# Score and maximum matmuls of a head in two blocks of three key tiles, with the cluster work of a pair moved a head earlier

## The diff under test

TensorE leaves the float32r matmuls twice a head: after key tile 0 for the clusters (in even heads) and three value products of the head before, and after key tile 3 for the denominators and three products of this head, with the turn of the maxima behind them. Each key tile has two maxima, one behind each half of its scores; tiles 4 and 5 carry the first four of the head after next. The turned maxima lie in banks 3 and 7 and are copied by two instructions. The clusters of a pair, their maximum and the first subtraction stand in an even head, the rest of that chain and the turned rows in the odd head behind it. Rounding, squares and normalisation move to other places of the same loops.

```diff
-        ps_max = [psum[:, 3 + i, 0:HALF] for i in range(NM)]
-        ps_m = psum[0:1, 3:5, 0:HALF]
+        ps_max = [psum[:, 4 - i, 0:HALF] for i in range(NM)]
+
+        ROW = 2 * P
+        ps_m = [psum[0:1, 3, 0:ROW], psum[0:1, 7, 0:S - ROW]]
         ps_cluster = psum[:, 7, 0:2 * TG]
...
+                if h == -1:
+                    below_max(1)
                 if h % 2 == 1 and pairs and G > 0:
-                    below_max(G)
+                    ranked(G)
                 if live(h):
                     add(h, 1)
                 if h % 2 == 1 and pairs and G > 0:
-                    ranked(G)
+                    below_first(G)
                 if h % 2 == 0 and pairs and h >= -2:
                     rest(G, 0)
                 if live(h):
@@ -616,10 +620,10 @@
                     add(h, 3)
                 if h == 13:
                     add_squares(0, 2)
-                if h % 2 == 1 and pairs and G > 0:
-                    below_first(G)
                 if live(h):
                     add(h, 4)
+                if h % 2 == 0 and 2 <= (h + 4) // 2 < NPAIR and h >= 0:
+                    below_max((h + 4) // 2)
                 if h == 13:
...
-                s.activation(q2[h // 2 % 2][0:1, h % 2, :].rearrange("o (e q) -> o e q", e=2), ps_m,
-                             ACT.Copy).then_inc(m_copied, 1)
+                for e in range(2):
+                    s.activation(q2[h // 2 % 2][0:1, h % 2, ROW * e:S if e else ROW], ps_m[e],
+                                 ACT.Copy).then_inc(m_copied, 1)
...
-                        for n in {0: (0,), 1: (1, 2), 2: (3,), 3: (4,), 5: (5,)}.get(kt, ()):
+                        for n in {0: (0, 1, 2), 3: (3, 4)}.get(kt, ()):
                             round_heads(G, n)
-                    if kt == 4 and live(h + 1):
-                        copy_m(h + 1)
-                    if odd and kt == 5:
-                        one_hot(G)
-                    if h == 9 and kt > 2:
-                        square(0, kt - 3)
-                        if kt == 5:
-                            square(0, 3)
+                    if h % 2 and 1 <= (h + 1) // 2 < NPAIR and kt == 0:
+                        round_heads((h + 1) // 2, 5)
                     if h == 14 and kt == 3:
                         root(0)
-                    if h == 15 and kt < 2:
-                        round_x(0, 2 * kt)
-                        round_x(0, 2 * kt + 1)
+                    if odd and h > 0 and kt == 3:
+                        one_hot(G)
+                    if kt == 3 and live(h + 1):
+                        copy_m(h + 1)
+                    if h == -1 and kt == 5:
+                        one_hot(1)
+                    if h in (11, 13) and kt == 0:
+                        square(0, h - 11)
+                        square(0, h - 10)
+                    if h == 15 and kt in (2, 3):
+                        round_x(0, 2 * kt - 4)
+                        round_x(0, 2 * kt - 3)
                     if h == BH - 1 and kt in (1, 3):
...
                 if h == BH - 1:
-                    add_last(1)
-                    rest_of_wi(0, 0, 0, IN1)
-                    add_last(2)
-                for w in range(2, U):
-                    if live(h + 1):
-                        take_max(h + 1, w)
-                    if rows and w == 4:
-                        turn_rows(GR)
-                    if odd and GO > 1 and w == 4:
-                        cluster_max(GO)
-                    if h == 14 and w == 10:
-                        mean_squares(0, psum[:, 7, G_TOK - 4:G_TOK])
-                if live(h + 1):
-                    join_max(h + 1)
-                if odd:
-                    first_max(GO)
-                if h == 14:
-                    reciprocal_rms(0)
-                if live(h - 1):
-                    finish(h - 1)
-                if h == 14:
                     dve.wait_ge(rr_wide, 1)
                     dve.wait_ge(par_in, 3 * DMA)
                     for c in range(DT):
                         normalise(0, c, psum[:, 7, :])
+                    add_last(1)
+                    rest_of_wi(0, 0, 0, IN1)
+                    add_last(2)
+                for w in range(4, U):
+                    if live(h + 1):
+                        take_max(h + 1, w)
+                    if h % 2 == 0 and 2 < (h + 4) // 2 < NPAIR and w == 5:
+                        cluster_max((h + 4) // 2)
+                    if odd and h > 0 and w == 8:
+                        first_max(GO)
+                if live(h + 1):
+                    join_max(h + 1)
+                if h == 14:
+                    mean_squares(0, psum[:, 7, G_TOK - 4:G_TOK])
+                if h == 0:
+                    cluster_max(2)
+                if h == -1:
+                    first_max(1)
+                if live(h - 1):
+                    finish(h - 1)
+                if h == 14:
+                    reciprocal_rms(0)
+                if odd and h > 0:
+                    turn_rows(GO)
                 if live(h + 2):
-                    take_max(h + 2, 0)
-                    take_max(h + 2, 1)
+                    for w in range(4):
+                        take_max(h + 2, w)
+                        if h == -1 and w == 1:
+                            turn_rows(1)
...
-                    pe.wait_ge(m_copied, h + 1)
+                    pe.wait_ge(m_copied, 2 * (h + 1))
...
+                if w == 1:
+
+                    wait(pe, m_copied, 2 * h - 1)
                 if w == 0:
...
-                    wait(pe, m_copied, h)
...
-                pe.wait_ge(cl_dve, 4 * min((h + 2) // 2, NPAIR - 2) + 1)
+                pe.wait_ge(cl_dve, 4 * min((h + 3) // 2, NPAIR - 2) + 1)
...
+                wait(pe, rden_set, 4 * (h - 2) + 1)
+                if h == 1:
+                    pe.wait_ge(cl_dve, 4 + 1)
                 for j in range(KT):
-                    last = t.matmul(ps_m[:, j // 3, P * (j % 3):P * (j % 3) + P], m_row[:, j:j + 1], ident_r[:],
-                                    start=True, stop=True)
+                    to = ps_m[j // 2 > 0][:, P * (j % 2 if j < 2 else j - 2):][:, 0:P]
+                    last = t.matmul(to, m_row[:, j:j + 1], ident_r[:], start=True, stop=True)
...
-                wait(pe, rden_set, 4 * (2 * G - 5) + 1)
+                wait(pe, rden_set, 4 * (2 * G - 6) + 1)
...
+            MAX_AT = ((4, 5), (6, 7), (8, 9), (10, 11), (0, 1), (2, 3))
+            MAX_AT_FIRST = ((2, 3, 4), (5, 6, 7), (8, 9), (10, 11), (), (0, 1))
+
             def slot(h, kt):
 
-                first = {0: 2, 1: 5, 2: 8, 3: 10}.get(kt)
-                top = live(h + 1) and first is not None
-                if kt == 5:
-
-                    if h == FIRST:
-                        first_clusters()
-                        pe.wait_ge(const_dve, N_CONST_DVE)
-                        pe.wait_ge(still_set, 1)
-                        for n in range(5):
-                            keep_running(G_TOK)
-                    elif h % 2 == 0 and (h + 4) // 2 < NPAIR:
+
+                of = h + (2 if kt > 3 else 1)
+                some = MAX_AT_FIRST[kt] if of == 1 else MAX_AT[kt]
+                if not live(of):
+                    some = ()
+                if (h, kt) == (FIRST, 5):
+                    first_clusters()
+                    pe.wait_ge(const_dve, N_CONST_DVE)
+                    pe.wait_ge(still_set, 1)
+                    for n in range(5):
+                        keep_running(G_TOK)
+                if (h, kt) == (-2, 3):
+                    cluster(1)
+                    for n in range(17):
+                        keep_running(G_TOK)
+                if live(h):
+                    scores(h, kt, 0)
+                for w in some[:1]:
+                    maxima(of, w)
+                if live(h):
+                    scores(h, kt, 1)
+                for w in some[1:]:
+                    maxima(of, w)
+
+                if kt == 0 and live(h - 1):
+                    if h % 2 == 0 and (h + 4) // 2 < NPAIR:
                         cluster((h + 4) // 2)
-                    if h == -2:
-                        for n in range(17):
-                            keep_running(G_TOK)
-                    if h == 14:
+                    for j in range(3, KT):
+                        pv(h - 1, j)
+                    if h == BH - 1:
                         pe.wait_ge(rden_set, 4 * 13 + 1)
                         widen_rr(0, 7)
-                    if live(h + 2):
-                        maxima(h + 2, 0)
-
-                ahead = top and kt != 2 and (h, kt) != (0, 0)
-                if ahead:
-                    maxima(h + 1, first)
-                if live(h):
-                    scores(h, kt, 0)
-                if top:
-                    maxima(h + 1, first + ahead)
-                if kt == 5 and live(h + 2):
-                    maxima(h + 2, 1)
-                if live(h):
-                    scores(h, kt, 1)
```

(25 more changed lines are left out.)

## What the kernel has to compute

```python
q_assign = argmax(q_n @ c_n.T)          # and k_assign, 16 clusters
mask = q_assign[:, None] == k_assign[None, :]
scores = where(mask, scale * q @ k.T, -1e9)
attn = exp(scores - max(scores)); attn /= sum(attn) + 1e-9
x = attn @ v
rms = sqrt(mean(x * x) + 1e-6); xn = x / rms * rms_g
x = (silu(xn @ w_gate) * (xn @ w_val)) @ w_out
out = (s * relu(x @ w_in) ** 2 + b) @ w2_out
```

## Baseline

| | |
|---|---|
| time, median of 3 | 774.75 us (773.98 to 774.95) |
| profiled execution, own time | 774.53 us |
| its span | 772.9 us |
| TensorE busy | 756.5 us, 98% |
| VectorE busy | 586.1 us, 76% |
| ScalarE busy | 382.5 us, 49% |
| GpSimd busy | 206.1 us, 27%; 165.55 us of the 193 us from 52 to 245 us |
| granted TensorE clock | 0.999 of full |
| starts of two score matmuls in a row | 170.75 us and 170.92 us |
| starts of `denominators` of three heads | 161.17, 174.37 and 186.83 us |

### Profiler output for the unedited kernel

One profiled execution on the slowest core, in us unless ns is written; L12 is line 12 of the kernel. 1 busy time (PEld: TensorE's weight loads), 2 busy tenths in 40 slices (PEclk: granted clock), 3 DMA queues, 4 the chain that ended last, 5 costly groups with the idle time before them and its releaser, 6 DMA issues. The chain is left out here.

```text
span 772.9 us, 10945 instructions
## 1 busy us (share of the span) xinstructions
PE 756.5 (98%) x3677; PEld 584.5 (76%) x3677; DVE 586.1 (76%) x918; ACT 382.5 (49%) x628; POOL 206.1 (27%) x151
## 2 busy tenths in 40 slices
PE   6899999999999999999999999999999999999998
PEld 4666666665657888888888888888888878888886
DVE  6587768776768554567888999999888898888644
ACT  5566766677574222344444443332356463353543
POOL 4589999999970100200000000000000000000000
PEclk9999999999999999999999999999999999999999
DMA  4434434442404323133223222121224112201242
GB/s 154 116 99 117 118 99 129 118 114 62 144 17 151 115 81 109 55 109 102 88 82 109 69 82 82 41 82 53 71 83 123 54 53 72 82 27 42 96 149 96
DMA packets 35921, 70.48 MB, mean 91 GB/s; under 512 B 6120, under 2 KB 10216, under 8 KB 35872
## 3 DMA queue, kind: packets, MB, share of 16 engines
q1 hardware_dynamic: 35248, 69.05, 28.8%
q10 hardware_dynamic: 624, 0.82, 0.3%
HBM read 52.50 MB, written 3.15 MB: 72 GB/s over the span
## 5 line engine op out<-in xcount | busy, mean ns | idle before, releaser
L1060 DVE TENSOR_REDUCE m_half<-psum 128x1 f32<-128x384 f32 x192 | 104.4, 557 | 51.7 <-PE psum L1616 51.0
L581 POOL TENSOR_TENSOR arena<-arena 128x768 f32<-128x768 f32 x75 | 137.3, 1831 | 19.9 <-ACT arena L660 15.8
L660 ACT ACTIVATE arena<-psum 128x384 f32<-128x384 f32 x192 | 87.6, 486 | 58.8 <-PE psum L1593 56.6
L1616 PE MATMUL psum<-k,q 80*128 80x384 f32 x192 | 72.2, 377 | 3.6 <-DMA k<-k 2.5
L1626 PE MATMUL psum<-arena,vv 128*64 128x384 f32 x384 | 72.6, 499 | 0.0
L1590 PE MATMUL psum<-q,k 81*128 81x384 f32 x192 | 66.0, 344 | 0.5 <-DMA q<-q 0.5
L1593 PE MATMUL psum<-q,k 128*128 128x384 f32 x192 | 65.1, 339 | 0.1
L1616 PEld LDWEIGHTS psum<-k,q 80*128 80x128 f32 x192 | 35.9, 187 | 36.3 <-issue 22.9
L1346 DVE TENSOR_TENSOR spare<-spare,psum 128x512 f32<-128x512 f32 (+1 forms) x63 | 51.1, 811 | 10.7 <-PE psum L1788 10.0
L1285 DVE TENSOR_TENSOR k<-raw_all,q 128x512 fp32r<-128x512 f32 x56 | 38.6, 689 | 25.7 <-ACT q L833 25.6
L833 ACT ACTIVATE q<-raw_all 128x512 fp32r<-128x512 f32 x56 | 35.1, 626 | 35.8 <-PE psum L1813 19.3
(11 more groups left out here) (276 smaller groups left out, 1860.5 us busy)
## 6 DMA issues: line engine op xcount, KB each, us to landing
raw_all<-w_dram SPq DMA_DIRECT2D x120, 256.0 KB, 2.7
raw_all<-qk_dram SPq DMA_DIRECT2D x8, 768.0 KB, 4.7
raw_all<-w_dram SPq DMA_DIRECT2D x12, 512.0 KB, 3.6
spare<-w_dram SPq DMA_DIRECT2D x20, 256.0 KB, 3.2
vv<-v_dram SPq DMA_DIRECT2D x8, 384.0 KB, 3.4
q<-lo SPq DMA_DIRECT2D x8, 384.0 KB
x_t<-misc SPq DMA_DIRECT2D x32, 96.0 KB, 2.2
k<-lo SPq DMA_DIRECT2D x8, 378.0 KB
```

The source lines that it names most:

```text
L581: g.tensor_tensor(acc[h % 2][:], first[:], p_of(h, i)[:], ALU.add).then_inc(added, 1)
L660: s.activation(p_of(h, kt)[:, HALF * e:HALF * e + HALF], psum[:, n % NS, 0:HALF], ACT.Exp, scale=SCALE).then_inc(exped, 1)
L1060: d.tensor_reduce(m_half[:, w // 2, w % 2:w % 2 + 1], ps_max[w % NM], AX.X, ALU.max).then_inc(max_taken, 1)
L1616: t.matmul(ps_max[w % NM], q1[p][0:KM, i, P * j:P * j + P], k1[p][0:KM, i, HALF * f:HALF * f + HALF], start=True, stop=True).then_inc(max_ ...
```

## On the chip

Slower: a run takes 1.7% more time than it did.

The changed kernel took 787.89 us (median of 4, 786.21 to 787.97) against 774.85 us before (773.98 to 775.13, measured beside it): ratio 1.0168, 95% interval 1.0152 to 1.0183. It is 13.0 us slower. The forecast was 778.5 us, with 783 us as its upper bound: the right way, and by less than a third of the size.

A forecast was written before the change was run, and what follows sets the result against it. TensorE was taken to bound attention. Minus 5 (changes of type), plus 3 (VectorE's pace), plus 7 (cluster maximum waits), minus 1 (start) gave about 4 us slower: 778.5 us, range 770.5 to 783.

The forecast's parts named there:

- The wait itself: TensorE's maximum 11 held for its bank in each of six odd heads: 1.0 to 1.4 us each, 6 to 8 us.
- the step from sign to ranking: In odd heads, GpSimd's ranking (1.00 us) after ScalarE's sign, ahead of the cluster maximum, which ends 1.35 us after reduction 8.
- The saving: Each head leaves the score and maximum matmuls for float32 value products twice, not three times: 5 us less over sixteen heads.
- one change of type less: One switch between score or maximum matmuls and float32 value products removed from each head, costing about 0.3 us.
- VectorE's pace: Six maxima per block at 0.55 us each on VectorE against TensorE's 0.53 us: 3 us more waiting over the heads.
- The second term: TensorE waiting for VectorE's reductions: 0.17 us in each block against 0.06 us in each of two before.
- The first term: The saved change of type in each head, about 0.3 us, including some 0.1 us at the end of the value products.
- the products' end: Part of a change of type's cost, where TensorE leaves the float32 value products: some 0.1 us.
- Squares, normalisation and row copies stay off the path: In the attention part, this moved work was claimed not to hold up TensorE; no cost was counted.
- The start: Earlier rounding may save 1 to 2 us of copy waits at the start of attention; counted as minus 1.

## Looking back

### Why the direction was right and the size wrong

**The main cause.** In six odd heads VectorE takes the cluster maximum between the reductions of maxima 8 and 9, and waits there 1.8 us for GpSimd's ranking. Two PSUM banks hold the maxima, so maximum 11 cannot start before reduction 9, and TensorE, which runs in order, stands still for 2.0 to 2.2 us, 12.3 us in all. With that one instruction moved behind the joined maximum no wait for a reduction is left, and the kernel took 775.9 us in place of 787.9 us: 12.0 of the 13.0 us. That is a net figure: the move brought a new hold of about 1.06 us into six heads, so the waits and what followed them cost more than 12 us.

**The wait itself was foreseen; its length was not.** The prediction counted reduction 8, exponentials, sign, ranking and cluster maximum, put the end of this chain 1.35 us after reduction 8, and came to 1.0 to 1.4 us for each head, 6 to 8 us. The chain took 2.33 us and the waits 2.0 to 2.2 us. The mis-sized term is the step from sign to ranking. It took GpSimd to be free there. GpSimd had 1.14 us of the even head's last addition left, because the change had put the first subtraction (0.84 us) into the even head, beside two remainders of 1.8 us each and five additions of 1.8 us, 13.7 us of work in a head of about 13 us. With the ranking ahead of that addition the chain took 1.28 us, close to the forecast, the six waits fell to 5.8 us and the kernel took 782.4 us.

**The second effect of the same waits was left out of the sum.** Behind three of the six waits TensorE's clock stood at its lower level of 1.2 GHz for some microseconds: the products of three key tiles took 4.05 us in place of 2.11 us. The prediction's sum had no term for it. With the waits filled by nine idle matmuls the heads were as long as before, and the kernel took 784.0 us, 3.9 us less; its one execution at a full clock took 781.8 us. So the clock was worth about 3 to 6 us; the three slow stretches of the trace add up to 5.7 us. The Trainium skill ("TensorE: Matmul & The Clock Gate", Part 1) knows two levels, 1.2 and 2.4 GHz, and a clock given by how busy the array has been; the doubled products agree with the first, and the filled waits with the second, though two of the four executions with them still had a granted clock of 0.993. That the clock held behind three of six equal waits shows that this term has a spread. The profile of the kernel before, with a granted clock of 0.999, shows no fall from which its price could have been read; other executions of that kernel went down to 0.993.

**The saving was real, and larger than forecast.** A head without cluster work and without such a wait went from 12.46 us (denominators at 45.53 and 57.99 us before) to 12.01 us (200.62 and 212.63 us after), 0.45 us less. The prediction had 0.3 us for one change of type less, against 0.2 us of more waiting for VectorE's pace. The second term was too high. From maximum 0 to maximum 5 of a block of six it is 2.71 us (176.14 to 178.85 us) where TensorE's own pitch gives 5 x 0.525 = 2.63 us: 0.08 us a block, not 0.17 us. Why VectorE held TensorE so little no run isolates. The first term was somewhat low: denominators, products and the turn of the maxima with it filled 5.42 us of a head before (1.89 us from 99.48 us, 1.44 us from 104.00 us, 2.09 us from 108.00 us) and 5.18 us after (3.09 us from 102.65 us, 2.09 us from 109.91 us), 0.24 us less, where 0.1 us was counted for the products' end.

**"Squares, normalisation and row copies stay off the path" was wrong.** Before, ScalarE loaded its tables for the root and for the exponential again (1.28 us each) in one go between the exponentials of key tiles 3 and 4, while TensorE turned the maxima and made the products of two key tiles; the one wait listed for TensorE there is 0.29 us, for VectorE. After, the sum of squares comes with the denominators after key tile 3. The second load stands behind the copy of the turned maxima and right ahead of the exponentials of key tile 4, and TensorE has filled its three score banks:

ScalarE's timeline of the changed kernel in head 14.

```profile
225.09 1.28 ACT L713 ACT_TABLE_LOAD   x1
226.96 0.21 ACT L713 ACTIVATE rms<-ms 128x4 f32<-128x4 f32 x1 [0.58 <-DVE ms L1116]
229.30 0.85 ACT L685 ACTIVATE q<-psum 1x256 fp32r<-1x256 f32 x2 [2.13 <-PE psum L1672]
230.17 1.28 ACT L664 ACT_TABLE_LOAD   x1
231.46 2.52 ACT L664 ACTIVATE arena<-psum 128x384 f32<-128x384 f32 x6
```

TensorE waits 1.64 us for the exponential of 231.46 us, and 0.70 us more in head 15, where the exponentials of a key tile stand behind a rounding of weights. From the denominators in head 14 to the last ones it took 27.2 us (224.88 to 252.08 us) against 25.3 us (213.01 to 238.35 us) before. With the cluster maximum moved and the root replaced by a plain copy, which needs no table load, the kernel was 0.40% faster than the one before (interval 0.27 to 0.52%), where the moved maximum alone had left it 0.13% slower.

**The start came out as forecast.** The wait of 0.95 us for a copied operand in head 0 is gone, and with the cluster maximum moved the first denominators start at 44.26 us in one trace and 44.49 us in another, in place of 45.53 us: 1.0 to 1.3 us sooner against 1 us forecast. But such waits did not stand at the start alone, as the prediction has it: the kernel before had three more in later heads, two for a copied operand (0.24 us at 114.94 us and 1.30 us at 192.71 us) and one for ScalarE's copy of the maxima (0.22 us at 153.30 us). They are gone too, and those three heads had been 1.8 us longer in all than others of their kind. This saving was missing from the sum.

**What adds up.** A wait of TensorE costs more than its listed length here. The maximum held for 2.01 us starts 2.35 us after the score before it (99.93 to 102.28 us), where the pitch is 0.18 us, and the denominators follow it after 0.37 us in place of 0.27 us. The starts of the denominators in the changed kernel, a head with a wait of 2.04 us and one without, at full clock:

```profile
61.24 0.87 PE L1655 MATMUL psum<-arena,ones 128*64 128x384 f32 x4
75.55 0.87 PE L1655 MATMUL psum<-arena,ones 128*64 128x384 f32 x4
...
200.62 0.87 PE L1655 MATMUL psum<-arena,ones 128*64 128x384 f32 x4
212.63 0.87 PE L1655 MATMUL psum<-arena,ones 128*64 128x384 f32 x4
```

That is 14.31 us against 12.01 us, so 2.3 us each. From the first denominators to those in head 14 there are thirteen heads: at 0.45 us less they make minus 5.9. The six waits make plus 13.7, the clock behind them plus 5.7, the three vanished waits minus 1.8, the end of attention plus 1.9, and the start minus 1. That is 12.6 us, against 13.3 us between the two profiled spans (786.2 and 772.9 us) and 13.0 us between the medians; the rest is not assigned. In the prediction's terms: changes of type and VectorE's pace together saved about 6 us and not 2, the six waits cost 13.7 us and not 7, and the clock (3 to 6 us) and the end of attention (1.9 us) stood in the sum at nothing. The first of these errors hid part of the others.

### What to carry to other kernels

An instruction that waits for a chain over three engines must not stand among instructions that free a ring of two buffers for the bottleneck engine; put it behind the last of them, and time the chain with what each engine still has to finish, not with the chain's own durations alone. When a small instruction of ScalarE that needs other tables is moved, look at where both loads fall, the one for it and the one back. Price a new wait of TensorE by its length and by what the clock does behind it: a wait of 2 us cost 0.3 us more in lost pitch and, where the clock fell, 1.5 to 2.6 us on top.

### What was not expected of the hardware

- Six waits of the same length, 2.0 to 2.2 us, in heads with the same work: behind three of them the clock fell to half, behind three it did not. From denominators to the turn of the maxima it took 2.73 us (102.65 to 105.38 us) at full clock, and 4.41, 5.32 and 4.18 us (from 46.74, 157.09 and 187.15 us) behind the three others, 1.5 to 2.6 us more.
- Nine matmuls whose result nobody reads, put into a wait that stays as long as it was, made the kernel 3.9 us faster (784.0 in place of 787.9 us).
- A table load took 1.28 us each time, and the exponential behind one of them started 0.01 us after its end (231.45 and 231.46 us). The Trainium skill ("ScalarE: Activation LUTs", What ACT_TABLE_LOAD costs) gives 1283 ns for the load, which agrees, and 1380 ns more for a drain; no such time shows here.
